# First tile ahead of the next pair's softmax in block one, constants as operands, and another order at a change of pass

### What does this kernel compute?

```python
# q, k, v: (4, 8, 768, 64); mem_k, mem_v: (4, 8, 8, 64); chunk 32, left 16, right 8
for c in range(nc):
    scores = scale * np.matmul(q_c, k_full.transpose(0, 1, 3, 2))   # k_full: memory + context
    scores = scores - np.max(scores, axis=-1, keepdims=True)
    a = np.exp(scores)
    a = a / (np.sum(a, axis=-1, keepdims=True) + 1e-09)
    out[:, :, c_start:c_end] = np.matmul(a, v_full)
...
# first MLP: x (3072, 512), w_in (512, 2048), w_out (2048, 512)
h = x @ w_in
r = np.maximum(h, 0.0)
g = s * (r * r) + b
y = g @ w_out
...
# second MLP: w_gate, w_val (512, 1536), w_out (1536, 512)
g = x @ w_gate
silu = g * (1.0 / (1.0 + np.exp(-g)))
val = x @ w_val
return silu * val @ w_out
```

### What does the change do?

Four things are changed. The constants -1/8 and 1e-9 are placed in a column of SBUF, and the two small operations on the row maxima and row sums read them as an operand (tensor_tensor in place of tensor_scalar). In block 0 at f = 0, VectorE does the affine step of the hidden tile before it takes the next pair's scores, and the low part before the maximum and the subtraction; ScalarE rounds the tile before it splits two weight pieces. TensorE does that pair's transposes at f = 3 ahead of the second product and its outputs behind it. At a change of pass in the second MLP, part 5 of x is rounded at step 0 of the new pass, behind the copy of the first gate bank, and GpSimd makes its low part behind the issue of the load of wv_parts and not ahead of it.

```diff
-        sb_col = sb("sb_col", [P, 2], F32)
+        columns = sb("columns", [P, 4], F32)
+        sb_col, constants = columns[:, 0:2], columns[:, 2:4]
...
@@ gpsimd, second MLP
                 if n:
                     load_parts(n, 1)
                     if step == 0:
-                        late_x_low(j, ORDER[5])
-                        late_x_low(j, ORDER[6])
+                        for q in ORDER[4:]:
+                            late_x_low(j, q)
...
-                if step == NP2 - 1 and j + 1 < PASSES:
-                    late_x_low(j + 1, ORDER[4])
@@ tensor, mlp1_block
+                    late = t == 0 and f in (T_STEP[0], O_STEP[0])
+                    if t == 0 and f == O_STEP[0]:
+                        transposes(first, att_ps)
-                    if with_attention and f in O_STEP:
+                    if with_attention and f in O_STEP and not late:
                         outputs(first + O_STEP.index(f), att_ps[:, 0, :])
                     if f >= 2:
                         y_add(t, f - 2)
-                    if with_attention and f in T_STEP:
+                    if t == 0 and f == O_STEP[0]:
+                        outputs(first, att_ps[:, 0, :])
+                    if with_attention and f in T_STEP and not late:
                         transposes(first + T_STEP.index(f), att_ps)
@@ scalar, mlp1_block
-                    for n in splits[f]:
-                        split_weight(n)
+                    if t or f:
+                        for n in splits[f]:
+                            split_weight(n)
                     act.wait_ge(g_ready, NF1 * t + f + 1)
                     if f >= 4:
                         act.wait_ge(g_used, NF1 * t + f - 3)
                     nc.scalar.copy(hid_hi[:, f % 4, :], hid[:, f % 2, :]).then_inc(g_hi_ready, 1)
+                    if t == f == 0:
+                        for n in splits[f]:
+                            split_weight(n)
@@ scalar, second MLP
                 if j and step == 0:
+                    x_high(j, 5)
                     x_high(j, 4)
                     x_high(j, 3)
...
                 m_high(n, 3, c_of[1][:, 0, :], 1, 0)
-                if coming:
-                    x_high(j + 1, 5)
@@ vector, add_eps (every pair)
-                nc.vector.tensor_scalar(row_sum[:, n % 2, :], row_sum[:, n % 2, :], EPS, None,
-                                        ALU.add).then_inc(sum_ready, 1)
+                nc.vector.tensor_tensor(row_sum[:, n % 2, :], row_sum[:, n % 2, :],
+                                        constants[:, 1:2].to_broadcast([P, 2 * NPACK]), ALU.add).then_inc(sum_ready, 1)
@@ vector, mlp1_block
-                    if scored:
+                    very_first = t == 0 and f == 0
+                    if scored and not very_first:
                         take_scores(first + S_STEP.index(f), att_ps)
                     dve.wait_ge(square_ready, NF1 * t + f + 1)
                     nc.vector.tensor_scalar(hid[:, f % 2, :], hid[:, f % 2, :], sb_col[:, 0:1], sb_col[:, 1:2],
                                             ALU.mult, ALU.add).then_inc(g_ready, 1)
                     if summed:
                         normalise(first + S_STEP.index(f - 1))
-                    if scored:
+                    if very_first:
+                        take_scores(first, att_ps)
+                    elif scored:
                         find_max(first + S_STEP.index(f))
                         subtract_max(first + S_STEP.index(f))
                     dve.wait_ge(g_hi_ready, NF1 * t + f + 1)
                     nc.vector.tensor_tensor(hid_lo[:, f % 4, :], hid[:, f % 2, :],
                                             hid_hi[:, f % 4, :].bitcast(F32), ALU.subtract).then_inc(g_split, 1)
+                    if very_first:
+                        find_max(first)
+                        subtract_max(first)
@@ vector, first_shift (the four pairs of block 0)
-                nc.vector.tensor_scalar(row_max[:, pair % 2, :], row_max[:, pair % 2, :], -SCALE, None,
+                nc.vector.tensor_tensor(row_max[:, pair % 2, :], row_max[:, pair % 2, :],
+                                        constants[:, 0:1].to_broadcast([P, 2 * NPACK]),
                                         ALU.mult).then_inc(first_shift_ready, 1)
...
             nc.vector.memset(x_raw[:, 0, 0:2 * P], 0.0).then_inc(zeros_ready, 1)
+            nc.vector.memset(constants[:, 0:1], -SCALE).then_inc(constants_ready, 1)
+            nc.vector.memset(constants[:, 1:2], EPS).then_inc(constants_ready, 1)
+            dve.wait_ge(constants_ready, 2)
```

More of the change, by code:

```diff
@@ L194, in build @@
         zeros_ready = sem("zeros_ready")
+        constants_ready = sem("constants_ready")
         first_mask_ready = sem("first_mask_ready")
```

### Where does the old version spend its time?

How to read it: one execution, slowest core, us unless ns; L and a number is a source line. 1 busy time by engine, 2 the same in 40 slices (tenths; PEclk the granted TensorE clock), 3 DMA queues, 4 the chain that set the end, 5 groups by cost and what they waited for, 6 DMA issues and landing times.

```text
span 1168.6 us, 16578 instructions
## 1 busy us (share of the span) xinstructions
PE 1152.6 (99%) x6432; PEld 941.8 (81%) x6432; DVE 604.5 (52%) x875; ACT 436.3 (37%) x705; POOL 319.3 (27%) x310
## 2 busy tenths in 40 slices
PE   7999999999999999999999999999999999999998
PEld 6788888888888888888887888887888887788887
DVE  4554433453343434333257665566565657566665
ACT  5654544554454455444353222223122223222211
POOL 3644133203313221420034511114431114111110
PEclk9999999999999999999999999999999999999999
DMA  8443344434533543430316444445744444444442
GB/s 259 142 120 95 100 149 158 149 132 152 176 128 140 174 151 110 167 116 36 140 58 214 163 162 158 159 163 198 265 151 152 151 152 171 174 162 162 162 162 108
DMA packets 44140, 176.64 MB, mean 151 GB/s; under 512 B 5024, under 2 KB 5408, under 8 KB 36384
## 3 DMA queue, kind: packets, MB, share of 16 engines
q1 hardware_dynamic: 35136, 84.10, 21.5%
q0 software_dynamic: 7776, 84.94, 19.8%
q10 hardware_dynamic: 1152, 6.55, 1.4%
HBM read 134.68 MB, written 40.89 MB: 150 GB/s over the span
## 4 chain that ended last, share of the span: by engine, by line
PE 91%; DMA 3%; DVE 3%; ACT 1%; POOL 1%; issue 1%; ACTq 0%; DVEq 0%
PE ps L642 9%; PE ps L644 8%; PE ps L645 8%; PE ps L596 8%; PE ps L571 7%; PE ps L597 7%; PE ps L598 7%; PE ps L573 7%; PE ps L572 7%; PE ps L662 5%; PE ps L663 5%; PE ps L661 5%; PE ps L564 2%; PE ps L552 2%; PE ps L539 1%; DMA wv_parts<-w_in_scratch 1%
## 5 line engine op out<-in xcount | busy, mean ns | idle before, releaser
L1058 DVE TENSOR_TENSOR c_half<-ps,c_half 128x512 f32<-128x512 f32 x180 | 124.1, 690 | 78.3 <-PE ps L645 75.5
L1003 DVE TENSOR_SCALAR hid<-hid,sb_col 128x512 f32<-128x512 f32 x96 | 56.0, 583 | 196.0 <-ACT hid L808 196.0
L596 PE MATMUL ps<-hid_hi,w_hi 128*128 128x512 f32 x384 | 153.9, 401 | 1.6 <-DVE hid_lo L1011 1.6
L571 PE MATMUL ps<-x_hi,w_hi 128*128 128x512 f32 x384 | 152.5, 397 | 0.0
L597 PE MATMUL ps<-hid_lo,w_hi 128*128 128x512 f32 x384 | 150.3, 391 | 0.0
L573 PE MATMUL ps<-x_hi,w_lo 128*128 128x512 f32 x384 | 149.9, 390 | 0.0
L598 PE MATMUL ps<-hid_hi,w_lo 128*128 128x512 f32 x384 | 149.8, 390 | 0.0
L572 PE MATMUL ps<-x_lo,w_hi 128*128 128x512 f32 x384 | 149.7, 390 | 0.0
L453 POOL TENSOR_TENSOR y_sb<-stage,y_sb 128x896 fp32r<-128x896 f32 (+1 forms) x36 | 66.4, 1845 | 281.9 <-ACT y_sb L796 279.1
L470 POOL TENSOR_TENSOR sg<-c_half,sg 128x512 f32<-128x512 f32 x54 | 69.7, 1293 | 224.7 <-ACT sg L868 223.8
L806 ACT ACTIVATE hid<-ps 128x512 f32<-128x512 f32 x96 | 57.2, 596 | 179.2 <-PE ps L573 179.2
(11 more groups left out here) (99 smaller groups left out, 1902.1 us busy)
## 6 DMA issues: line engine op xcount, KB each, us to landing
wg_parts<-w_in_scratch POOLq DMA_DIRECT2D x18, 1792.0 KB, 8.9
wv_parts<-w_in_scratch POOLq DMA_DIRECT2D x18, 1792.0 KB, 7.5
w_in_scratch<-y_sb SPq DMA_DIRECT2D x48, 448.0 KB, 2.7
wo<-w_out_scratch POOLq DMA_DIRECT2D x18, 1024.0 KB, 5.2
stage<-w SPq DMA_DIRECT2D x68, 256.0 KB, 3.2
k_sb<-k_t SPq DMA_DIRECT2D x20, 384.0 KB, 4.3
v_sb<-v_t SPq DMA_DIRECT2D x20, 384.0 KB, 4.1
x_scratch<-y_sb ACTq DMA_DIRECT2D x6, 1024.0 KB, 3.9
```

What stands on the lines that cost most here:

```text
L571: nc.tensor.matmul(bank, hi, x_hi[:, k, :], start=(k == 0), stop=False)
L596: nc.tensor.matmul(y_ps[d], hi, hid_hi[:, f % 4, :], start=(f == 0), stop=False)
```

### How long did it take before?

| | |
|---|---|
| median of 3 runs | 1169.57 us (1169.22 to 1172.04) |
| profiled execution, time | 1170.5 us |
| profiled execution, span | 1168.6 us |
| TensorE (PE) busy | 1152.6 us, 99% |
| VectorE (DVE) busy | 604.5 us, 52% |
| ScalarE (ACT) busy | 436.3 us, 37% |
| GpSimd (POOL) busy | 319.3 us, 27% |
| granted TensorE clock, mean | 0.999 of full speed |

### Faster or slower?

Change in run time: -0.39%.

| | before | after |
|---|---|---|
| median | 1170.44 us (1168.74 to 1172.04, 8 runs) | 1164.99 us (1164.82 to 1167.47, 8 runs) |
| profiled execution: time, span | 1170.5, 1168.6 us | 1166.81, 1165.0 us |
| TensorE busy | 1152.6 us | 1152.6 us |

The ratio after to before is 0.9961, 95% interval 0.9951 to 0.9971. That is 0.39% or 4.6 us faster by the ratio, just beyond 0.3%; the medians differ by 5.45 us. Of the eight executions after, five lie between 1164.82 and 1164.99 us and three between 1166.64 and 1167.47 us; the profiled one is among the three, so the two spans differ by 3.6 us only. TensorE's busy time is the same in both profiles; the gain is waiting that went away.

What follows compares the result with a forecast made beforehand. TensorE, busy 99% of the span, was taken to bound the kernel, so only its waits could be won: 0.5 + 1.6 + 0.9 + 0.4 = 3.4 us off, giving 1166.3 us, range 1164.8 to 1168.8.

Steps and rivals of the forecast that it cites:

- the tile ahead: First block: the first hidden tile's low part ends near 36.1, before TensorE's tile product ends (36.9); the 1.6 us wait goes.
- the later transposes and outputs: First block: the delayed pair's transposes and outputs move half a step later; 0.9 us of waits for pt_sb should go.
- the one on the constants: At the start: scaling the third pair's maximum takes about 0.2 us as tensor_tensor, not 0.72; about 0.5 us comes off.
- The term for the changes of pass: Changes of pass: the wv_parts load, issued ahead of GpSimd's low part, is in time; TensorE's 0.4 us in two places goes.
- The feared loss: ScalarE's later exponential and weight splits, or a late low part at a pass change, add some 4 us of waits: 1170.5 us.
- little slack: Changes of pass: the low parts keep about their old times, with little slack; no size given.

### Why was the prediction right, and which of its terms was not?

The forecast was 1166.3 us and 3.4 us of gain; measured were a median of 1164.99 us, inside the range of 1164.8 to 1168.8 but only 0.2 us from its lower end, and a ratio of 0.9961, 4.6 us of gain. The forecast held a time within 0.3% to be likelier (0.54) than a gain beyond it (0.42), and the gain was beyond it, 0.39%.

**The main cause is the order of the work in the first block.** In the kernel before, TensorE stood still for the low part of the first hidden tile (1.63 us) and for pt_sb, the copy of the next pair's transposed probabilities (0.85 us). In the changed one neither wait is there, and TensorE takes 17.15 us where it took 19.91 us between the scores of f = 0 and of f = 4. With that order alone put back the ratio to before is 0.9982 and no longer 0.9961, 2.5 us, and the stretch takes 19.88 us. The forecast of 1.6 + 0.9 = 2.5 us was right in place and nearly in size (2.76 us by the traces).

**The two waits are not two separate gains.** The forecast put 1.6 us down to the tile ahead and 0.9 us to the later transposes and outputs. With the tile ahead but TensorE's old order, the stretch took 19.87 us: the wait for the low part turned into one of 1.88 us for the probabilities. With TensorE's new order but the old tile order it took 18.84 us. So by the traces, one of each kernel, the order on TensorE is worth 1.07 us alone, the tile ahead nothing alone, and both 2.76 us. The times of the three kernels do not show the split: the ratio to before is 0.9982 with both orders put back, 0.9982 with TensorE's alone, and 0.9983 with that of VectorE and ScalarE alone. Here VectorE did not have both results early; the product that uses the later one had to be moved too.

**The failed step is the one on the constants**: that the scaling of a row maximum, as a tensor_tensor with the constant in SBUF, would take 0.2 us and bring 0.5 us. Beside a GpSimd operation it took 0.40 and 0.71 us, and it ended within 0.03 us of that operation's end; as a tensor_scalar it takes 0.72 us beside GpSimd. With GpSimd idle either form takes 0.17 us. With the constants put back in the instruction the ratio to before stayed at 0.9961; its interval (0.9950 to 0.9972) would not exclude 0.5 us, but in that run the operations last 0.72 us and again end within 0.03 us of GpSimd's. The forecast took the length to be the instruction's own, though what it showed was a wait for GpSimd. The Trainium skill, "SBUF — State Buffer", section "Who interferes with whom", says that a VectorE instruction with two inputs in SBUF contends with a GpSimd instruction that reads SBUF, that a tensor_scalar can enter a 2-port mode and contends with GpSimd in it, and that in this mode whoever issues first has the shared ports for the whole instruction and blocks the other; the traces here agree in what they show of it, with ends at 14.31 and 14.34 us, 17.19 and 17.21 us, 21.29 and 21.30 us for the two-input form. By that rule neither form of the operation escapes.

**The term for the changes of pass was too small**: 0.4 us was forecast from the two recorded waits for the load of wv_parts, and the traces show 0.85 and 0.49 us. With the order at a change of pass put back the kernel's ratio to before was 0.9977, 1.9 us worse than the changed kernel. Two things were left out. A wait costs TensorE more than its row says: before the change, the starts around a recorded wait of 0.24 us were 0.64 and 0.34 us apart where 0.23 us is the steady distance, 0.5 us in all, and the two such waits together 0.95 us. And the late load is a risk: it is issued 7.4 us ahead of its product, while such loads take 8.8 us in the median; in one execution with the old order it came 2.25 us late, and the granted clock fell to 0.50 behind that. The run that put ScalarE's rounding back where it was and kept the load ahead had no such wait and the ratio 0.9948, so the place of the load is what pays.

**The feared loss did not come.** The forecast named new TensorE waits of some 4 us as the way to no gain at all. The later exponential and weight splits made no new wait in the first block, with little to spare: the outputs start at 46.73 us without a wait, while the copy they need is at work from 45.68 to 46.69 us. At both changes of pass the low part of part 4 of x, to which the forecast gave little slack, holds TensorE up by 0.3 us in the changed kernel (starts 0.45 and 0.31 us apart, and 0.44 and 0.31 us, steady 0.23 us); before the change it was 0.2 us (0.32 and 0.31 us), so 0.1 us each is new.

That the sum came out near is in part luck, because the terms erred both ways: 0.5 us of constants that never came, 0.3 us more in the first block and at least 0.9 us more at the changes of pass. The rest of the difference to the 4.6 us of the ratio is within its interval of 3.4 to 5.7 us.

### What carries over to other kernels?

When two results of one engine feed the same consumer, moving one ahead can make the other late; forecast the consumer's next wait before counting the first one as won, and move the consumer's order with it. Before rewriting a small operation that is sometimes slow, compare its end with the end of the other engine's operation beside it: if the two agree, it is probably waiting, and another form of the same operation with its inputs in the same memory may wait too, as it did here. A large load that the next stage needs should be issued ahead of arithmetic on the same queue, even where the recorded wait is only 0.2 us: compare the time from its issue to its use with the durations of all such loads, and not with the one wait.

### What did the runs show of the hardware?

- A short wait costs a stream of products more than the wait. By the distances of the starts a recorded wait of 0.24 us cost 0.5 us, one of 1.63 us cost 1.9 us (2.02 and 0.34 us where 0.23 us is steady), and one of 0.85 us cost 0.9 us (1.24 us where 0.32 us stands in the changed kernel).
- The granted clock differs at the start from one execution to the next. Busy times by stretch, from 20 to 24 us (the stretch, its length, busy time and count of TensorE, its weight loads, VectorE, ScalarE and GpSimd, then the granted clock, the share of the DMA engines and GB/s), first with all of block 0's order put back, then with VectorE's and ScalarE's order alone put back:

```profile
20.00:24.00 4.00, 4.00 (x16) 3.41 (x17) 1.89 (x3) 1.08 (x3) 3.66 (x4) 0.50 1.05 276
```

```profile
20.00:24.00 4.00, 3.21 (x57) 2.64 (x56) 1.95 (x5) 3.43 (x5) 3.66 (x4) 1.00 1.05 286
```

  The streams are the same up to the scores of f = 0, and these start at 35.34 us in the first and at 31.99 us in the second: 3.4 us, not far from what the whole change is worth. Of that, 1.1 us are there at the first transposes (15.07 and 14.01 us), with the clock at 1.00 in both up to 16 us, so they are not the clock's; the other 2.3 us come between 16 and 28 us, where the first had 0.68, 0.50 and 0.97 in stretches of 4 us and the second 1.00. A span can therefore not be compared without that mark.
- The wait of 1.6 us for c_half comes early in the last pass, behind a store of the output that VectorE waits for (5.0 us idle before 1008.57 us in the changed kernel, 3.1 us in one without the wait). It is in the profiled executions of the kernels before and after, is 0.2 us with the constants put back, and absent in those of the other five. So the change neither makes nor removes it, and it moves a single span by as much as half of the gain.
